# Reordering the first batch of an attention, channel-mix and Fourier kernel on one core

## What was changed

Only batch 0 is touched, and of the steady loop nothing. The loads of k, q and v for batch 0 all go to SyncE's queue, in the order k, first half of q, v, second half of q, weights; ScalarE's queue keeps the two small vectors mu. Gates 2 and 3 of the first half are written to banks 4 and 5 instead of taking banks 6 and 7 a second time, and the turns of the second half of q move from behind the gates to behind the first two "up" products. The next batch's k maximum, its subtraction, exponential and kv move two steps later in the half, the second half's attention one step later. VectorE subtracts k's maximum ahead of the maximum of q's second half, and several weight splits change place or engine. TensorE makes 16 transposes of the identity into bank 5, which nothing reads, before it starts kv.

```diff
     FIRST = dict(kmaxT=0, kbc=1, qT=0, xT=12)
-    FIRST_GATES = [3, 18]
-    FIRST_USES = 36
+    FIRST_GATES = [3, 16]
+    FIRST_USES = 34
...
+    def first_gate(c):
+        return misc(gate_use(0, 0, c)) if c < 2 else bank[2 + c]
...
@@ SyncE @@
-        for h in range(H // 2):
-            sp.dma_start(kn[:, :, h], ...).then_inc(k_first_in, DMA)
-        for t in range(NT):
-            sp.dma_start(qn[:, t], ...).then_inc(q_first_in if t < NT // 2 else q_in, DMA)
-        for n in range(R_READY):
-            chunk_load(sp, n)
-        (the loads of mu_k and mu_r)
-        for n in range(R_READY, SLOTS):
+        for h in range(H):
+            sp.dma_start(kn[:, :, h], ...).then_inc(k_first_in if h < H // 2 else k_in, DMA)
+        load_first_q(range(JT), q_first_in)
+        load_v(0)
+        load_first_q(range(JT, NT), q_in)
+        for n in range(SLOTS):
             chunk_load(sp, n)
         sp.wait_ge(kv_first, 2)
         load_k(1)
         for n in range(SLOTS, K_READY + 2):
             chunk_load(sp, n)
+        load_v(1)
+        for n in range(K_READY + 2, K_READY + 4):
+            chunk_load(sp, n)
         wait_full(sp, first_use("qT", 5))
         load_q(1)
-        for n in range(K_READY + 2, K_READY + 4):
-            chunk_load(sp, n)
-        load_v(1)
...
@@ TensorE @@
+        def keep_clock(n):
+            for _ in range(n):
+                pe.transpose(bank[5][:, 0:P], ident[:], ident[:])
...
                 u = gate_use(b, h, c)
-                wait_free(pe, u)
+                if not begin or c < 2:
+                    wait_free(pe, u)
+                to = first_gate(c) if begin else misc(u)
...
-            if begin:
-                q_turn(0, range(NT // 2, NT))
...
             def up(f):
                 after(pe, sq_lo_done, NF * m + (f - 1))
+                if begin and f < 2:
+                    pe.wait_ge(gate_read, f + 1)
...
             up(0)
-            if beside and h == 0:
+            if begin:
+                q_turn(0, range(3, 5))
+            elif beside and h == 0:
                 k_max_turn(b + 1)
             up(1)
+            if begin:
+                q_turn(0, range(5, 6))
             for f in range(NF):
                 if f + 2 < NF:
                     up(f + 2)
                 if beside and h == 0:
-                    if f == 0:
+                    if begin and f == 2:
+                        k_max_turn(1)
+                    if f == (3 if begin else 0):
                         k_max_spread(b + 1)
-                    if begin and f in (3, 4):
-                        attend(0, 1, range(2 * f - 6, 2 * f - 5))
-                    if f == (5 if begin else 4):
+                    if begin and f in (4, 5):
+                        attend(0, 1, range(2 * f - 8, 2 * f - 7))
+                    if f == (7 if begin else 4):
                         kv(b + 1)
...
         k_max_spread(0)
+        keep_clock(16)
         kv_start()
...
@@ ScalarE @@
             for c in range(NC):
                 u = gate_use(b, h, c)
-                wait_full(act, u)
-                after(act, x2_made, 4 * m + (c - 3))
-                act.activation(gate[:, c], misc(u)[:, 0:HALF], ACT.Sigmoid).then_inc(misc_free[u[0]], 1)
-                if isinstance(b, int) and b == 0 and h == 0:
-                    chunk_hi(R_READY + 5 + c)
-            if isinstance(b, int) and b == 0 and h == 0:
-                q_turned(nc.scalar, 0, range(NT // 2, NT))
+                if begin and c >= 2:
+                    act.wait_ge(gate_first, c - 1)
+                    act.activation(gate[:, c], first_gate(c)[:, 0:HALF], ACT.Sigmoid).then_inc(gate_read, 1)
+                else:
+                    wait_full(act, u)
+                    after(act, x2_made, 4 * m + (c - 3))
+                    act.activation(gate[:, c], misc(u)[:, 0:HALF], ACT.Sigmoid).then_inc(misc_free[u[0]], 1)
+            if begin:
+                for n in range(R_READY + 4, R_READY + 6):
+                    chunk_hi(n)
...
-        for h in range(H // 2, H):
-            act.dma_start(kn[:, :, h], ...).then_inc(k_in, DMA)
-        for h in range(H):
-            act.dma_start(vn[:, :, ...], v[0, h]...).then_inc(v_in, DMA)
+        (the loads of mu_k and mu_r)
...
@@ VectorE @@
         k_part_max(0)
+        k_max(0)
         q_max(0, 0)
-        k_max(0)
-        q_max(0, 1)
         k_sub(0, 0)
         k_sub(0, 1)
+        q_max(0, 1)
...
-        q_sum_start()
         for c in range(NC):
             mix_r_start(c)
...
         mixed_lo_k_first()
-        for n in range(R_READY, K_READY, 2):
-            chunk_lo(n)
+        q_sum_start()
+        chunk_lo(R_READY + 4)
...
@@ GpSimd @@
         pool.wait_ge(xr_lo_done, 1)
+        for n in range(R_READY, R_READY + NC):
+            chunk_lo(n, pool)
         q_norm_second()
-        for n in range(R_READY + 1, K_READY + 2, 2):
+        for n in range(R_READY + NC + 1, K_READY + 2, 2):
             chunk_lo(n)
```

More of the change, by code:

```diff
@@ L230, in build @@
     x_first, kmix_first, xr_lo_first = sem("x_first"), sem("kmix_first"), sem("xr_lo_first")
-    kvn_first = sem("kvn_first")
+    kvn_first, gate_first, gate_read = sem("kvn_first"), sem("gate_first"), sem("gate_read")
     q_in, k_in, v_in = sem("q_in"), sem("k_in"), sem("v_in")
@@ L285, in build @@
     FIRST = dict(kmaxT=0, kbc=1, qT=0, xT=12)
-    FIRST_GATES = [3, 18]
-    FIRST_USES = 36
+    FIRST_GATES = [3, 16]
+    FIRST_USES = 34
     IN = dict(gate0=0, kmaxT=4, kbc=5, kv=6, gate1=8, qT=12, xT=18)
-    NEXT = dict(kmaxT=10, kbc=11, kv=16, qT=22, xT=28)
+    NEXT = dict(kmaxT=8, kbc=9, kv=14, qT=20, xT=26)
     USES = 26
@@ L294, in first_use @@
         if name == "qT":
-            u = 2 if n == 2 else 4 + n
+            u = 2 if n == 2 else 2 + n
         if name == "xT":
-            u = 8 + n
+            u = 6 + n
         return u % 2, u // 2
@@ L453, in chunk_lo @@
             chunks_ready(e, LATE_USED)
-        if n == R_READY:
-            e.wait_ge(chunk_lo_done[0], R_READY // 2)
+        if n == R_READY + NC:
+            e.wait_ge(chunk_lo_done[0], n // 2)
         e.tensor_tensor(lo, raw, hi.bitcast(F32), ALU.subtract).then_inc(chunk_lo_done[n % 2], 1)
@@ L486, in _, with load_first_q @@
         sp.dma_start(ident[:], ident_in).then_inc(const_in, DMA)
-        for h in range(H // 2):
-            sp.dma_start(kn[:, :, h], k[0, h].rearrange("(p t) d -> p t d", p=TOK)).then_inc(k_first_in, DMA)
-        for t in range(NT):
-            sp.dma_start(qn[:, t], q[0, :, t * TOK:(t + 1) * TOK, :].rearrange("h p d -> p h d")).then_inc(
-                q_first_in if t < NT // 2 else q_in, DMA)
-        for n in range(R_READY):
-            chunk_load(sp, n)
-        with nc.allow_non_contiguous_dma(reason="512 scale factors, once"):
-            sp.dma_start(mus[:, 0], mu_k.rearrange("(c p) -> p c", p=P)).then_inc(mu_in, DMA)
-            sp.dma_start(mus[:, 1], mu_r.rearrange("(c p) -> p c", p=P)).then_inc(mu_in, DMA)
-        for n in range(R_READY, SLOTS):
+        for h in range(H):
+            sp.dma_start(kn[:, :, h], k[0, h].rearrange("(p t) d -> p t d", p=TOK)).then_inc(k_first_in if h < H // 2 else k_in, DMA)
+        def load_first_q(ts, done):
+            for t in ts:
+                sp.dma_start(qn[:, t], q[0, :, t * TOK:(t + 1) * TOK, :].rearrange("h p d -> p h d")).then_inc(done, DMA)
+        load_first_q(range(JT), q_first_in)
+        load_v(0)
+        load_first_q(range(JT, NT), q_in)
+        for n in range(SLOTS):
             chunk_load(sp, n)
@@ L727, in half @@
                         pe.wait_ge(*((xr_lo_first, kc + 1) if kc < NC - 1 else (xr_lo_done, 1)))
-                    mm = split3(misc(u)[:, 0:HALF], wr_hi[:, kc, of], wr_lo[:, kc, of],
+                    mm = split3(to[:, 0:HALF], wr_hi[:, kc, of], wr_lo[:, kc, of],
                                 xr_hi[:, h, kc], xr_lo[:, h, kc], kc == 0, kc == NC - 1)
-                mm.then_inc(misc_full[u[0]], 1)
-            if begin:
-                q_turn(0, range(NT // 2, NT))
+                if begin and c >= 2:
+                    mm.then_inc(gate_first, 1)
+                else:
+                    mm.then_inc(misc_full[u[0]], 1)
             pe.wait_ge(xk_hi_done, m + 1)
@@ L778, in half @@
                 down(f)
-                if begin and f in (3, 4):
-                    attend(0, 1, range(2 * f - 5, 2 * f - 4))
+                if begin and f in (4, 5):
+                    attend(0, 1, range(2 * f - 7, 2 * f - 6))
                 if beside and h == 1:
@@ L976, in half @@
             m = 2 * b + h
+            begin = isinstance(b, int) and b == 0 and h == 0
             for c in range(NC):
                 u = gate_use(b, h, c)
-                wait_full(act, u)
-                after(act, x2_made, 4 * m + (c - 3))
-                act.activation(gate[:, c], misc(u)[:, 0:HALF], ACT.Sigmoid).then_inc(misc_free[u[0]], 1)
-                if isinstance(b, int) and b == 0 and h == 0:
```

(82 more changed lines are left out.)

## What the kernel has to compute

```python
q_s = exp(q - q.max(-1));  q_s /= q_s.sum(-1) + 1e-9          # over features
k_s = exp(k - k.max(2));   k_s /= k_s.sum(2) + 1e-9           # over tokens
x = q_s @ (k_s^T @ v)                                         # per head, then heads joined: [8, 576, 512]
x_prev = x shifted by one token
xk = mu_k * x + (1 - mu_k) * x_prev
xr = mu_r * x + (1 - mu_r) * x_prev
x = sigmoid(xr @ w_r) * (max(xk @ w_k, 0)**2 @ w_v)           # w_k 512x1024, w_v 1024x512
u = x + real(fft(fft(x, tokens), features))
un = (u - mean(u)) / sqrt(var(u) + 1e-6)
out = u + max(un @ w_ch1, 0) @ w_ch2                          # 512x2048, 2048x512
```

## The kernel as it stood

| | |
|---|---|
| median of 3 runs | 1635.68 us (1634.57 to 1640.82) |
| profiled execution, its own time | 1632.88 us |
| its span in the profile | 1631.1 us |
| TensorE busy | 1572.0 us (96%) |
| VectorE busy | 702.8 us (43%) |
| ScalarE busy | 522.6 us (32%) |
| GpSimd busy | 357.3 us (22%) |
| mean DMA rate | 73 GB/s |

### One profiled run, no edit

One profiled execution on the slowest core, in us unless ns is written; L12 is line 12 of the kernel. 1 busy time (PEld: TensorE's weight loads), 2 busy tenths in 40 slices (PEclk: granted clock), 3 DMA queues, 4 the chain that ended last, 5 costly groups with the idle time before them and its releaser, 6 DMA issues.

```text
span 1631.1 us, 25853 instructions
## 1 busy us (share of the span) xinstructions
PE 1572.0 (96%) x9744; PEld 1415.4 (87%) x9744; DVE 702.8 (43%) x1347; ACT 522.6 (32%) x984; POOL 357.3 (22%) x219
## 2 busy tenths in 40 slices
PE   3799999999999999999999999999999999999998
PEld 2689999999999999999988888888888888888887
DVE  5656464646464644588844223131222222231311
ACT  3546464545455554344432111111111111111110
POOL 2343332425151527577422000000000000000000
PEclk9999999999999999999999999999999999999999
DMA  8532323141404012466650202001020202020100
GB/s 160 145 88 59 88 59 94 51 112 32 116 32 112 29 33 91 162 204 219 205 191 27 78 1 77 0 30 47 0 77 0 77 0 77 0 77 0 52 1 26
DMA packets 163901, 119.48 MB, mean 73 GB/s; under 512 B 119109, under 2 KB 136710, under 8 KB 161798
## 3 DMA queue, kind: packets, MB, share of 16 engines
q1 hardware_dynamic: 156742, 116.97, 24.5%
q10 hardware_dynamic: 7104, 1.77, 0.7%
HBM read 80.96 MB, written 37.75 MB: 73 GB/s over the span
## 4 chain that ended last, share of the span: by engine, by line
PE 85%; DVE 4%; DMA 3%; POOL 2%; issue 2%; ACT 2%; SPq 1%; DVEq 0%; ACTq 0%; POOLq 0%
PE bank L336 26%; PE bank L338 26%; PE bank L337 26%; PE bank L685 2%; DMA x2T<-x_scratch 2%; PE bank L712 1%; PE bank L827 1%; POOL xk_lo L1574 1%; POOL xr_lo L1569 1%; PE bank L698 1%; PE bank L817 1%; DVE qmax L1215 1%; DVE kmix L1163 1%; DMA qn<-in_q 1%; DVE kmix L1161 1%
## 5 line engine op out<-in xcount | busy, mean ns | idle before, releaser
L1525 DVE SCALAR_TENSOR_TENSOR h_lo<-bank,h_hi 128x512 fp32r<-128x512 f32 x144 | 99.5, 691 | 565.0 <-ACT h_hi L1140 565.0
L1140 ACT ACTIVATE h_hi<-bank 128x512 fp32r<-128x512 f32 x144 | 86.2, 598 | 657.9 <-PE bank L338 657.9
L336 PE MATMUL bank<-unT_hi,w_hi 128*128 128x512 f32 x576 | 224.2, 389 | 1.7 <-DVE unT_lo L1475 1.7
L338 PE MATMUL bank<-unT_hi,w_lo 128*128 128x512 f32 x576 | 224.1, 389 | 0.0
L337 PE MATMUL bank<-unT_lo,w_hi 128*128 128x512 f32 x576 | 224.1, 389 | 0.0
L336 PE MATMUL bank<-xk_hi,wk_hi 128*128 128x288 f32 x512 | 159.5, 312 | 9.4 <-DVE sq_lo L1341 9.3
L336 PE MATMUL bank<-sq_hi,wv_hi 128*128 128x288 f32 x512 | 160.9, 314 | 4.9 <-DVE sq_lo L1341 4.9
L337 PE MATMUL bank<-xk_lo,wk_hi 128*128 128x288 f32 x512 | 153.0, 299 | 0.0
L338 PE MATMUL bank<-xk_hi,wk_lo 128*128 128x288 f32 x512 | 153.0, 299 | 0.0
L338 PE MATMUL bank<-sq_hi,wv_lo 128*128 128x288 f32 x512 | 151.3, 295 | 0.0
L337 PE MATMUL bank<-sq_lo,wv_hi 128*128 128x288 f32 x512 | 151.2, 295 | 0.0
(11 more groups left out here) (190 smaller groups left out, 3560.9 us busy)
## 6 DMA issues: line engine op xcount, KB each, us to landing
x_scratch<-x2o SPq DMA_DIRECT2D x64, 144.0 KB, 2.0
x2f_scratch<-x2f SPq DMA_DIRECT2D x32, 288.0 KB, 2.6
x2fT<-x2f_scratch SPq DMA_DIRECT2D x8, 1152.0 KB, 6.7
x2T<-x_scratch SPq DMA_DIRECT2D x8, 1152.0 KB, 7.1
u_scratch<-ub SPq DMA_DIRECT2D x48, 192.0 KB, 2.7
un<-u_scratch SPq DMA_DIRECT2D x9, 1024.0 KB, 7.8
ures<-u_scratch SPq DMA_DIRECT2D x9, 1024.0 KB, 5.9
out<-ob SPq DMA_DIRECT2D x36, 256.0 KB, 2.1
```

Source lines behind the costliest of these rows:

```text
L336: nc.tensor.matmul(out_, l_hi, r_hi, start=first, stop=False)
L338: return nc.tensor.matmul(out_, l_lo, r_hi, start=False, stop=last)
L1140: act.activation(h_hi[:, f % RING], bank[4 + f % 2][:], ACT.Relu).then_inc(h_hi_done, 1)
L1525: dve.scalar_tensor_tensor(out=h_lo[:, f % RING], in0=bank[4 + f % 2][:], scalar=0.0, in1=h_hi[:, f % RING].bitcast(F32), op0=ALU.max, op1 ...
```

## Expected

TensorE, busy 96% of the span, was taken as the bound. Gains of 3.5 + 6 + 4 + 2 = 15.5 us, less 2 us for moved weight splits, gave 1622 us, range 1612 to 1632 us.

## On the chip

New time over old: 0.9929, so faster.

| | before | after |
|---|---|---|
| median | 1635.12 us (6 runs) | 1623.68 us (6 runs, 1622.1 to 1626.91) |
| ratio of the times | | 0.9929, 95% interval 0.9911 to 0.9947 |
| span of the profiled execution | 1631.1 us | 1621.9 us |
| TensorE busy | 1572.0 us | 1574.6 us |

The change takes 11.4 us off the median. TensorE's work is the same but for the 16 transposes, so the gain is time in which TensorE stood idle or ran slowly. To see where, five starts of TensorE can be laid side by side; they are read from its timeline in both traces.

What follows compares the result with a forecast made beforehand.

Steps and rivals of the forecast that it cites:

- first premise: Whole kernel: TensorE is busy 96% of the span, so only its idle or low-clock time in batch 0 can pay.
- Later k chain, 4 us: First half of batch 0: moving the next batch's k maximum later takes 4 us off TensorE's 8.6 us of sq_lo waits.
- Start, 3.5 us: First 30 us: k's subtraction no longer waits for q's second half, so the first q's sum starts 3 to 4 us earlier.
- prediction's other side: Loads of batch 0: one queue delivers second q and w_r some 8 us late, waits only move, 1641 us; no separate chance.
- Gates, 6 us: First half's gates: four banks and later q turns drop TensorE's 3.3 and 2.9 us waits for gate reads, 6 us less.
- weight split in its new place: Batch 0: weight splits that land in new places cost 2 us, set against the gains.
- Clock, 2 us: 50 to 60 and 80 to 100 us: granted clock 0.72 and 0.83 could give 4.4 us at most, 2 counted.
- Transposes: Ahead of batch 0's kv: the 16 transposes fit into the 7.8 us for which kv waits; no gain counted.

## Looking back

### Why the prediction came out right, and where its reasons did not

The forecast of 1622 us stands beside a measured 1623.7 us, so the size was right, and so was the first premise, that only TensorE's idle or slow time in batch 0 can pay. Of its reasons some held, some had the wrong cause, and one had the wrong sign. That the sum came out is in part luck: its 4 us for the later k chain stand near the 5.6 us that the late part of the change brings, but these are 11.7 us won by the later attention, which the prediction did not look at, less 6.1 us lost by the later k chain.

**Main cause.** The largest part of the 11.4 us comes from the place where the attention of batch 0's second half is read. A half runs in eight steps, each with an up product, its relu and square, and a down product. In the kernel before, ScalarE's reads stood in the same step as the attention's products, ahead of the relu of the next step, and TensorE waited 4.45 and 2.90 us for the square that follows that relu. With the attention one step and its reads two steps later, and only what hangs on them moved along (their high and low parts and the next batch's kv), the kernel takes 1627.6 us against 1634.0 us before (ratio 0.9956), and both waits are gone. In the changed kernel with its k chain early, moving the attention early again takes the time from 1617.6 to 1629.3 us and brings both waits back, of 4.45 and 2.90 us.

**Later k chain, 4 us.** The prediction took 4 us off TensorE's waits in the first half and put them down to the next batch's k chain (k's maximum, subtraction and exponential) coming later. The step failed in its cause: the k chain late costs time. With it alone put back early the changed kernel takes 1617.6 us, 6.1 us less. Late, VectorE waits 2.38 us for k's spread maximum and then does k's subtraction and q's maximum (1.75 and 1.74 us) in one step ahead of a square, and TensorE waits 3.38 us there and goes on at the low clock (0.66 in 70 to 80 us, against 1.00); how much of it is the wait and how much the second piece was not run alone. The gain came from the attention, which the diff moves along with it and which the prediction did not look at; the two together, put back early, give 1629.3 us, so their sum is about 5.6 us.

**Start, 3.5 us.** The mechanism was right: VectorE no longer holds k's subtraction back for the second half of q, and the sum of the first q starts 5.0 us earlier. The first gate came 4.7 us earlier. Some half of it seems to reach the end: with VectorE's first order as before the first gate starts 3.9 us later and the median is 1626.2 us, 2.5 us more, though the intervals overlap a little. That one queue loads the inputs changes nothing (two queues as before: 1623.5 us). The second half of q landed at 22.5 us, not at the 24 us of the estimate, and the 8 us of delay in the prediction's other side did not come.

**Gates, 6 us.** The prediction had four banks and later q turns remove two waits for gate reads, of 3.3 and 2.9 us. Both did go, and TensorE's first up product came 6.5 us nearer to the first gate, some 2 us of it because the q turns now stand behind it. But the four banks are not why the time fell: with two banks again the kernel takes 1622.0 us, with a 2.42 us wait back in the gates. The 3.3 us wait was for the read of a bank, but that read, ScalarE's last sigmoid, itself stood behind a weight copy that waited 3.83 us for its chunk. What was won there meets a later stop, GpSimd's 1.7 us for w_k and 2.4 us for q, and 2.7 us of the 6.5 are gone by the first down product. The first of these is a weight split in its new place, for which the prediction took 2 us off; the second comes from VectorE's sum of q's second half, which the change puts behind the low parts of the first up product's input and which starts at 44.7 us. Moving ScalarE's weight copies out of the gates in the kernel before shows the same: the first up product starts 4.4 us earlier, then TensorE waits 6.58 us for k's maximum, and the time is 0.18% longer. How much the new places of the q turns and of the w_k splits bring was not run alone. All parts but the late ones together (the changed kernel with k chain and attention early) make 0.22%, with an interval of 0.09% to 0.36%, and VectorE's first order is among them. So about 3 us of the 11.4, what the start's 2.5 and the late part's 5.6 leave, have no single part shown as their cause.

**Clock, 2 us.** They did not come. The granted clock rose from 0.72 to 0.83 in 50 to 60 us and from 0.83 to 1.00 in 80 to 100 us, but it fell to 0.66 in 30 to 40 us and in 70 to 80 us, from 0.86 and 1.00. There TensorE had just waited, 3.42 us for q and 3.38 us for the low part of a square, and went on at the lower of its two levels (1.2 of 2.4 GHz): an up product's matmuls follow each other at 0.24 us behind the second wait, and at 0.13 us at 57.7 us, where the work runs on without one.

**Transposes.** The prediction said that they fit into kv's wait, and gave them no gain. That held: without them the kernel takes 1621.0 us, no more than with them. In the changed kernel's trace they end 2.0 us before v lands, and kv then begins as slowly as without them, 11 products in 2 us in both. The Trainium skill (TensorE: Matmul & The Clock Gate, section "What's actually happening") says that the lower rate is the default state and that activity releases it; this case's trace agrees for kv itself, which comes from 11 to 20 products in 2 us while it runs. In three other traces with the same code up to there, kv started 0.6 to 0.7 us behind the transposes and took 5.6 instead of 7.3 us; in a fourth, with the loads by two queues and 0.7 us, it took 7.5 us. So they can make kv faster, but it does not pay: TensorE then waits up to 5.1 us for VectorE's q, and the first gate starts no earlier (35.3 to 36.0 us, against 35.0 us without them).

### What to carry to other kernels

Where engines run their lists in order, put the read of a product one step behind the step that makes it, so that the reader has already served the main chain when it comes to wait. Give each step of the main chain at most one side piece per engine, and look for the step that holds two, or one that has to wait first. A wait that is taken away at one place is worth only what the next stop lets through, so measure at a milestone behind the next few stops; here the start of the second half's gates told nearly all of the time (what follows it took 1526.9 to 1529.4 us in nine traces of ten), the start of the first up product did not. And find what the reader of a bank was itself waiting for before a second bank is given: here it was a weight chunk.

### What the runs showed of the hardware that was not expected

A small instruction of VectorE can be held up by a long one of GpSimd. Adding the epsilon to 96x24 sums took 0.17 us before; in the changed kernel it took

```profile
26.01 1.10 DVE L1250 TENSOR_SCALAR qrec<-qrec 96x24 f32<-96x24 f32 x1
```

and ended at 27.11 us, when this one of GpSimd ended, at 27.08 us:

```profile
24.32 2.76 POOL L1590 TENSOR_TENSOR qn<-qn,qmax 96x1536 f32<-96x1536 f32 x1 [6.66 <-DVE qmax L1241]
```

With VectorE's first order as before, the same instruction took 1.30 us and ended at 32.85 us, as a pair of GpSimd's weight splits (30.33 us, 2.50 us) ended at 32.83 us. The Trainium skill (SBUF — State Buffer, section "SBUF: two separate sides") calls the port pair that VectorE and GpSimd share an exclusive lock, held for a whole instruction, by GpSimd or by certain kinds of VectorE instruction, while the other blocks; both traces agree with it for this add, which took 0.9 and 1.1 us more. Where no instruction of GpSimd is under way the add is short again: in the changed kernel it takes 0.17 us for the second half of q. And not every instruction of VectorE is held up: the sum ahead of the add and the reciprocal behind it ran beside GpSimd's instructions in 1.74 and 0.30 us, as in the kernel before, where GpSimd was idle (1.75 and 0.30 us).

```profile
24.24 1.74 DVE L1248 TENSOR_REDUCE qrec<-qn 96x24 f32<-96x1536 f32 x1
27.15 0.30 DVE L1252 RECIPROCAL qrec<-qrec 96x24 f32<-96x24 f32 x1
46.47 0.17 DVE L1261 TENSOR_SCALAR qrec<-qrec 96x24 f32<-96x24 f32 x1
```

The granted clock can read 1.00 where the products are slow. Without the transposes, the stretch of 20 to 22 us shows 1.00 and 11 products; in the changed kernel the same 11 products stand beside 0.50. Near the start of a trace the count of products in a stretch is the safer sign.
